# Low parts of the first Winograd sums moved to GpSimd, low parts of the output weights moved behind the first step

## The edit

- GpSimd subtracts all nine low parts of the sums of pairs 0 to 2 (`kind_lo`), which VectorE did before.
- VectorE makes S3 of pairs 0, 1 and 2 ahead of the other sums of pairs 1 and 2; ScalarE's high parts follow that order. The counter `s_step` is split in `s3_made` and `s12_step`.
- P7, `f` = 0, of the first step also waits for all sums of pair 1 and the low part of its block, since it writes over the bank that they are read from.
- The two low parts of w2 (`w2_low`) are made by VectorE after the first step and not in its middle. The first output tile takes its passes in the order high x high, low hidden x high weights, high hidden x low weights, each over all four `c`, so that the low weights come last.

```diff
@@ gpsimd
+            for g in range(3):
+                i, j = KIND[g]
+                for p in range(3):
+                    pool.wait_ge(kind_hi[g], p + 1)
+                    if g:
+                        pool.wait_ge(s_made, p + 1)
+                    here = xs_f[:, p, 1, i:j, :].rearrange("p a c -> p (a c)")
+                    pool.tensor_tensor(xs[:, p, 1, i:j, :, :].rearrange("p a k c -> p (a k c)"), here,
+                                       xs[:, p, 0, i:j, :, :].rearrange("p a k c -> p (a k c)").bitcast(F32), ALU.subtract).then_inc(kind_lo[g], 1)
@@ scalar
-            for p in range(2):
+            for p in range(3):
                 v_high(p)
             kind_high(0, 0)
             kind_high(1, 0)
-            v_high(2)
+            kind_high(0, 1)
+            kind_high(0, 2)
             kind_high(2, 0)
-            kind_high(0, 1)
             kind_high(1, 1)
-            kind_high(0, 2)
             for f in range(2):
                 copy_first(f)
             kind_high(1, 2)
@@ vector
-                        def middle():
-                            for p in range(3):
-                                kind_low(2, p)
-                            w2_low(0, 0, 1, 0)
-                            w2_low(0, 0, 0, 1)
-
-                        step(m, half, 0, middle)
+                        step(m, half, 0)
+
+                        w2_low(0, 0, 0, 1)
+                        w2_low(0, 0, 1, 0)
                         outputs(m, half, 0, 0, True)
@@ vector
             s_sums(0)
+            s_sum(1, 0)
+            s_sum(2, 0)
+            for i in range(1, 4):
+                s_sum(1, i)
             v_low(1)
-            s_sums(1)
+            for i in range(1, 4):
+                s_sum(2, i)
             v_low(2)
-            s_sum(2, 0)
-            for p in range(3):
-                kind_low(0, p)
-            s_sum(2, 1)
-            s_sum(2, 2)
-            s_sum(2, 3)
-            for p in range(3):
-                kind_low(1, p)
@@ tensor, products
+                    elif name == "P7" and begin and not f and not b:
+                        pe.wait_ge(s_made, 2)
+                        pe.wait_ge(v_lo, 2)
@@ tensor, outputs
+                    if begin and k == 0:
+                        for x, (hp, wp) in enumerate(((0, 0), (1, 0), (0, 1))):
+                            for c in range(4):
+                                if x < 2:
+                                    pe.wait_ge(hd_lo if x else hd_hi, by_step(m, half, b, 8, 3 + c))
+                                elif c % 2 == 0:
+                                    pe.wait_ge(w2_lo, by_unit(m, half, 2, 1 + c // 2))
+                                h_ = h_lo[c][:, here] if hp else h_hi[:, c, here]
+                                mm = pe.matmul(ps[:, 6 + k % 2, :], h_, w2s[:, wp, c, :], start=(x == 0 and c == 0), stop=(x == 2 and c == 3))
+                        mm.then_inc(m2y, 1)
+                        x2_transposed(3 + k)
+                        continue
```

More of the change, by code:

```diff
@@ L455, in build @@
         v_lo = sem("v_lo")
-        s_step = sem("s_step")
+        s3_made = sem("s3_made")
+        s12_step = sem("s12_step")
         s_made = sem("s_made")
@@ L1089, in kind_high @@
                 i, j = KIND[g]
-                if g < 2:
-                    act.wait_ge(s_step, 3 * p + (1, 3)[g])
+                if g == 0:
+                    act.wait_ge(s3_made, p + 1)
+                elif g == 1:
+                    act.wait_ge(s12_step, 2 * p + 2)
                 else:
@@ L1678, in s_sum @@
                     dve.wait_ge(v_hi, 2 * p + 1)
-                    dve.tensor_tensor(s3, a11, s1, ALU.subtract).then_inc(s_step, 1)
+                    dve.tensor_tensor(s3, a11, s1, ALU.subtract).then_inc(s3_made, 1)
                 elif i == 1:
-                    dve.wait_ge(s_step, 3 * p + 1)
-                    dve.tensor_tensor(s1, a22, s1, ALU.add).then_inc(s_step, 1)
+                    dve.wait_ge(s3_made, p + 1)
+                    dve.wait_ge(v_hi, 2 * p + 2)
+                    dve.tensor_tensor(s1, a22, s1, ALU.add).then_inc(s12_step, 1)
                 elif i == 2:
-                    dve.wait_ge(s_step, 3 * p + 2)
-                    dve.tensor_tensor(s2, s1, a11, ALU.subtract).then_inc(s_step, 1)
+                    dve.wait_ge(s12_step, 2 * p + 1)
+                    dve.tensor_tensor(s2, s1, a11, ALU.subtract).then_inc(s12_step, 1)
                 else:
-                    dve.wait_ge(s_step, 3 * p + 3)
+                    dve.wait_ge(s12_step, 2 * p + 2)
                     dve.tensor_tensor(s4, a12, s2, ALU.subtract).then_inc(s_made, 1)
@@ L1692, in s_sums @@
                     s_sum(p, i)
[L1694 to L1701, removed]
             def s_low(p):
@@ L1707, in s_low, with step @@
                                   xs[:, p, 0, 3:7, :, :].rearrange("p a k c -> p (a k c)").bitcast(F32), ALU.subtract).then_inc(s_lo, 1)
-            def step(m, half, b, inserted=None):
+            def step(m, half, b):
                 def add(item, slot, f, copies):
@@ L1725, in step @@
                     hidden(part[:, 0, f, :], f, 0, 1 + f)
-                if inserted:
-                    inserted()
                 for f in range(2):
```

## The program it belongs to

```python
attn_out = _attn_ref(**attn_kwargs)                 # banded + global attention, 2 x 8 heads, 768 x 64
x = attn_out.transpose(0, 2, 1, 3).reshape(1536, 512)
x = _moe_ref(x=x, **moe_kwargs)                     # 8 experts, one per token, 512 -> 1024 -> 512
p = domain_probs / (domain_probs.sum(-1, keepdims=True) + 1e-09)
for e in range(4):                                  # third layer: all four experts on all 1536 tokens
    h = np.maximum(x @ w1[e], 0.0)
    out += p[:, e:e + 1] * (h @ w2[e])
```

## The kernel as it stood

| what | value |
| --- | --- |
| profiled execution, its own time | 757.19 us |
| span of that execution in the trace | 755.3 us |
| PE (TensorE matmul) busy | 734.7 us, 97% |
| DVE (VectorE) busy | 465.2 us, 62% |
| ACT (ScalarE) busy | 324.7 us, 43% |
| POOL (GpSimd) busy | 78.1 us, 10% |
| chain that ended last, PE's share | 92% |
| mean granted TensorE clock | 0.986 of full speed |

### One profiled run, no edit

One profiled execution on the slowest core, in us unless ns is written; L12 is line 12 of the kernel. 1 busy time (PEld: TensorE's weight loads), 2 busy tenths in 40 slices (PEclk: granted clock), 3 DMA queues, 4 the chain that ended last, 5 costly groups with the idle time before them and its releaser, 6 DMA issues.

```text
span 755.3 us, 11207 instructions
## 1 busy us (share of the span) xinstructions
PE 734.7 (97%) x4155; PEld 648.9 (86%) x4156; DVE 465.2 (62%) x932; ACT 324.7 (43%) x585; POOL 78.1 (10%) x114
## 2 busy tenths in 40 slices
PE   8999998799999899999999999999999999999996
PEld 4899898587888789899898898998989989899895
DVE  5776766798989976743753653564474275265442
ACT  3665665498988634322341330422333134043130
POOL 3101000126337000000000000000000000000203
PEclk8999999799999999999999999999999999999998
DMA  9869950799977210110110030030011002000102
GB/s 156 170 150 286 252 178 26 262 387 375 331 270 109 85 42 1 59 53 1 41 72 1 1 112 1 1 111 0 0 56 56 0 2 109 0 0 0 56 28 83
DMA packets 85969, 74.11 MB, mean 98 GB/s; under 512 B 52642, under 2 KB 58788, under 8 KB 85924
## 3 DMA queue, kind: packets, MB, share of 16 engines
q1 hardware_dynamic: 81924, 64.97, 28.5%
q0 software_dynamic: 3456, 8.43, 4.3%
q10 hardware_dynamic: 544, 0.13, 0.1%
HBM read 67.19 MB, written 6.33 MB: 97 GB/s over the span
## 4 chain that ended last, share of the span: by engine, by line
PE 92%; DVE 4%; issue 1%; ACT 1%; DMA 0%; SPq 0%; POOLq 0%; POOL 0%; DVEq 0%
PE ps L2176 34%; PE ps L2155 29%; PE ps L2053 12%; PE ps L1862 3%; PE ps L1887 2%; PE ps L1886 2%; PE ps L1871 2%; PE ps L1836 2%; PE ps L1905 1%; PE ps L2028 1%; PE ps L1895 1%; DVE X L1285 1%; DVE ql L1242 1%; DMA X<-in_k 0%; PE ps L2022 0%
## 5 line engine op out<-in xcount | busy, mean ns | idle before, releaser
L2155 PE MATMUL ps<-xs,w1s 128*128 128x384 f32 x1344 | 237.7, 335 | 2.5 <-DVE shared L1714 1.3
L2155 PEld LDWEIGHTS ps<-xs,w1s 128*128 128x128 f32 x1344 | 233.4, 188 | 5.6 <-DVE shared L1714 1.6
L2176 PE MATMUL ps<-w2s,h_hi 128*128 128x512 f32 x768 | 237.1, 390 | 0.0
L2176 PEld LDWEIGHTS ps<-w2s,h_hi 128*128 128x128 f32 x768 | 143.7, 188 | 29.3
L2176 PE MATMUL ps<-w2s,h_lo 128*128 128x512 f32 x384 | 149.8, 390 | 0.0
L1745 DVE SCALAR_TENSOR_TENSOR X<-ps,prn,X 128x512 f32<-128x512 f32 x84 | 63.1, 751 | 121.7 <-PE ps L2176 121.3
L1105 ACT ACTIVATE shared<-ps 128x384 f32<-128x384 f32 x94 | 45.2, 488 | 182.1 <-PE ps L2155 182.0
L1714 DVE TENSOR_TENSOR shared<-ps,shared 128x384 f32<-128x384 f32 x96 | 52.2, 556 | 91.2 <-ACT shared L1105 68.1
L2176 PEld LDWEIGHTS ps<-w2s,h_lo 128*128 128x128 f32 x384 | 72.1, 188 | 15.0
L1108 ACT ACTIVATE h_hi<-shared 128x384 fp32r<-128x384 f32 x96 | 49.7, 525 | 38.5 <-DVE shared L1714 38.5
L892 POOL DMA_INDIRECT out<-X,dst_i x12 | 11.6, 966 | 492.6 <-DVE X L1745 492.6
(11 more groups left out here) (194 smaller groups left out, 831.1 us busy)
## 6 DMA issues: line engine op xcount, KB each, us to landing
ring<-in_moe_w SPq DMA_DIRECT2D x24, 1024.0 KB, 13.1
raw<-in_moe_w SPq DMA_DIRECT2D x16, 1024.0 KB, 5.1
shared<-in_moe_w SPq DMA_DIRECT2D x8, 1024.0 KB
X<-in_v SPq DMA_DIRECT2D x16, 192.0 KB, 2.9
ys_d<-X SPq DMA_DIRECT2D x8, 384.0 KB, 3.3
X<-in_k SPq DMA_DIRECT2D x14, 192.0 KB, 4.2
shared<-in_q SPq DMA_DIRECT2D x14, 192.0 KB, 4.2
X<-in_v SPq DMA_DIRECT2D x16, 96.0 KB, 2.8
```

The lines of the kernel that those rows point to most:

```text
L2155: mm = pe.matmul(out_, w1s[:, wp, WI[name], c, f * P:(f + 1) * P], xs[:, 3 * b:3 * b + 3, xp, XI[name], c, :], start=(not onto and x == 0 ...
L2176: mm = pe.matmul(ps[:, 6 + k % 2, :], h_, w2s[:, wp, c, :], start=(x == 0 and c == 0), stop=(x == 2 and c == 3))
```

## Measured

The kernel needs nearly the same time, 0.16% less.

Over 20 runs of each kernel on one chip the changed kernel takes 756.23 us (754.7 to 757.9), the kernel before 757.76 us (756.15 to 759.57). The ratio is 0.9984 with a 95% interval of 0.9977 to 0.9992: faster by 0.16%, about 1.2 us (the medians themselves differ by 1.53 us). The profiled execution took 754.7 us, with a span of 752.9 us.

What follows compares the result with a forecast made beforehand. TensorE, busy 97% of the span, was taken as the bound. Gaps at P7 and P3 would bring the output tiles about 2.07 us forward, most given back, leaving 0.7 us: 756.9 us, range 756.0 to 758.3.

Steps and rivals of the forecast that it cites:

- Only the idle time inside the first step can be won: TensorE has no gap from its first output tile to the next products; three first-step gaps, 2.43 us in all, are winnable.
- P2's gap stays: First step, ahead of P2: the 0.36 us wait for the sums of pair 0 is left unchanged, gaining nothing.
- P7's gap goes, as S3's high parts come early: First step, ahead of P7: S3 of pair 2 has its high part near 251.0, winning about 0.8 of 0.79 us idle.
- the new wait: At P7, for the sums and low block of pair 1: ends near 252.15, just before P2 ends.
- P3's gap goes because the weights leave the step: First step, ahead of P3: additions no longer stand behind 2.35 us of low output weights on VectorE; 1.28 us vanish.
- TensorE reaches the output tiles 2.07 us earlier: End of the first step: with the gaps at P7 and P3 gone, TensorE starts the output tiles about 2.07 us earlier.
- Most is given back at the weights: First output tile: TensorE idles for the low weights, ready at 267.2; tile ends near 267.7, not 268.4, leaving 0.7 us.
- GpSimd is quick enough: GpSimd's subtractions take 0.4 to 0.8 us for 128x256, up to 1.3 for 128x512, early enough for P7, P6 and P3.
- The way to the other side, that GpSimd slows VectorE: GpSimd's subtractions take over twice the time or slow VectorE; P7 and P6 wait for low parts: 759.3 us; slower chance 0.08.

Runs made afterwards that it cites:

- the version with narrow waits: Against the kernel with one low output weight each on GpSimd and VectorE: P2 and P7 wait only for their bank's readers, pair 1's low block earlier; 754.87 us.

## Afterwards

### Why the prediction was right, and where its sum was off

The prediction said 756.9 us from 757.61, faster by 0.7 us. Measured were 756.23 us against 757.76, by the ratio 1.2 us. In the traces the stretch from P1's first matmul to the transposes behind the first output tile fell by 1.33 us, from 21.31 to 19.98. Time, direction and the small size came out; the sum fell short by about half.

**The main cause of the gain.** S3 of the later pairs is made first, and GpSimd takes nine subtractions off VectorE. With both, the stretch falls by 1.20 us (21.18 to 19.98, the low output weights moved in each case); S3 ahead alone gives 0.44 us and the subtractions alone 0.10. Moving the low output weights gives 0.13 us alone and 0.07 on top of the others. Each of the first two needs the other: with S3 ahead but nine low parts on VectorE, P7 starts early and then waits for low parts and copies; with the low parts on GpSimd but S3 late, P7 waits 0.97 us for S3's high parts.

The prediction had added this up differently. In its sum S3 ahead, as P7's 0.79 us, is the whole net gain, since P3's 1.28 us are given back as 1.37, and GpSimd's part is worth nothing. Measured, S3 ahead and the moved weights without GpSimd gain 0.57 us (21.31 to 20.74), and GpSimd adds 0.76 to that. So the prediction's own mechanism gave about what it said (0.57 for 0.7), and the part that it had put at nothing is more than half of the gain.

**Only the idle time inside the first step can be won.** Right. From the transposes to the end the two traces take 486.9 us each.

**P2's gap stays.** Right: 0.36 us before, 0.35 after. Taking that wait away as well, in a version with one low weight on GpSimd, moved it to smaller waits of P7 and P4 and a gap ahead of P3's second half (0.32 us) and left the total at 19.11 us against 19.09.

**P7's gap goes, as S3's high parts come early.** Right in the changed kernel, and so was the time of the new wait: the low part of pair 1 ended 5.02 us after P1's start, where the prediction's 252.15 makes 5.05. On the matmul row that wait does not show; the row of the weight loads stands still there for 0.22 us, and no longer does where this wait was narrowed and that low part made earlier. But the gap goes cleanly only because GpSimd makes the low parts, which the prediction had priced at nothing.

**P3's gap goes because the weights leave the step.** Half right. With the weights moved and nothing else, the gap goes. The cause is all that stands ahead of the additions on VectorE. With the weights back in the middle beside GpSimd's subtractions, they took 3.43 us instead of 2.35 and the gap was 1.23 us again.

**TensorE reaches the output tiles 2.07 us earlier.** This is the term that was mis-sized: measured from P1's first matmul it reached them after 15.81 us in place of 18.54, 2.73 us earlier. The prediction took the idle times printed on the matmul row as the price of the gaps. Removing one of 1.28 us by moving the weights alone brought TensorE forward by 1.52 us. In a later step all 84 matmuls of the hidden product stand in one row without a gap, and each takes 14.77 / 84 = 0.176 us, so 12 should take 2.11, and the row of 12 says 2.35: the last matmul of a row stands with its full length, which otherwise overlaps the next, and 0.24 us of idle time are hidden in it (a reading of the rows). Two gaps hide 0.48 us. The rest of the missing 0.66 is in holes too short for a gap: the row of 48 matmuls says 9.08 us where 48 x 0.176 + 0.24 is 8.69, a hole of 0.4 us (the weight loads show P4 waiting 0.35 us for ScalarE's copy, a wait that is gone in the changed kernel); the row of 72 in the changed kernel says 13.12 where 12.91 is due, 0.2 us. These split by rows of the trace, but only the 1.52 us were shown by an experiment.

**Most is given back at the weights.** Right in kind and size. The prediction gave back 2.07 - 0.7 = 1.37 us; the first output tile took 4.17 us in place of 2.77, so 1.40. With one weight made by GpSimd and the other by VectorE the 19.98 us became 19.09.

**GpSimd is quick enough.** Right, though the price for 256 columns was a little low: 0.73 to 0.75 us, and 1.05 to 1.07 for the two beside VectorE's low hidden values, where 0.4 to 0.8 was said. 512 columns took 1.31. No wait of TensorE ended on it in the changed kernel. VectorE takes 0.68 us for 512, so GpSimd takes 1.9 times as long.

The Trainium skill's page "GPSIMD Engine Reference", section "Performance versus the Vector engine", gives a ratio of 1.96 for an addition of 2048 fp32 columns. This trace agrees, with 1.31 / 0.68 = 1.9 for a subtraction of 512.

**The way to the other side, that GpSimd slows VectorE.** It happened without harm. Two low hidden values took 1.86 us in place of 1.03 beside the subtractions, and behind them VectorE waited another 0.90 us for ScalarE's copy, so the 0.83 us were idle time anyway. Where no idle time stood behind, it cost: with five needless copies on GpSimd beside later values the same stretch took 21.77 us, 1.79 more.

The Trainium skill's page "SBUF — State Buffer", section "SBUF: two separate sides", says that VectorE, with two SBUF inputs, and a GpSimd instruction that reads SBUF exclude each other for a whole instruction. The runs agree: 2.31 us for one value beside a subtraction of 1024 columns, 0.55 beside six fills, 0.54 for an addition from PSUM.

**What stays open.** Whether P3's wait in the version with narrow waits goes if GpSimd's output weight is kept away from VectorE's low hidden value ahead of it was not tried. That the low parts on GpSimd and S3 ahead gain more together than apart was measured; that P7's last pass and P4's copies are the whole of it was only read from the row of the weight loads. With the low parts on GpSimd and S3 late, P7 also started 0.2 us later than S3's high part explains; what held it is not known, and this may be 0.2 us of the 0.66 us that the two gain beyond their sum.

### What to carry to other kernels

Price a gap of TensorE by the start times of the rows around it against a row that runs freely, not by the idle time printed; here 1.28 us printed were 1.52. Work moved off a chain comes back at its new place: ask when its first reader wants it, and whether a third engine can have it ready, as here one of the two weights on GpSimd was worth more (0.89 us) than moving both behind the step (0.07). Give GpSimd work that reads SBUF only beside VectorE instructions with an operand in PSUM, or beside idle time of VectorE.

### What the runs showed of the hardware

- A VectorE instruction with both operands in SBUF waits for a GpSimd instruction that reads even one operand there (copies: three values 3.50 us in place of 1.48), and does not wait for one that only writes (fills: 1.49).
- The hold goes both ways, and the instruction that started first kept its length: a copy that began 0.03 us behind a VectorE instruction took 1.42 us in place of 1.04, and that instruction its usual 0.55. Five copies in a row took 6.02 us, where two took 2.03. Subtractions of 512 columns took up to 1.62 us in place of 1.31 beside waiting VectorE work.
- With executions of the same instructions the time up to P1 varies by 2.6 us (245.83 to 248.47), and the 487 us behind the first output tile by 0.5. The mean granted clock of the first 20 us sorts the fourteen traces: 1.00 of full speed with P1 at 245.83 to 246.80 us, 0.83 with 247.10 to 248.47. Five of the latter, with a mean of 0.97 in place of 0.98 from 20 to 245 us as well, have P1 at 248.30 or later. What set the clock was not looked for.
